# Three tiles of the first feed-forward layer computed together by a bilinear identity

**Profile.** How to read it: one execution, slowest core, us unless ns; L and a number is a source line. 1 busy time by engine, 2 the same in 40 slices (tenths; PEclk the granted TensorE clock), 3 DMA queues, 4 the chain that set the end, 5 groups by cost and what they waited for, 6 DMA issues and landing times.

```text
span 890.2 us, 15753 instructions
## 1 busy us (share of the span) xinstructions
PE 882.3 (99%) x6265; PEld 721.0 (81%) x6265; DVE 456.9 (51%) x757; ACT 393.8 (44%) x786; POOL 318.8 (36%) x408
## 2 busy tenths in 40 slices
PE   8999999999999999999999999999999999999998
PEld 6788888888888887888888877888888888888887
DVE  7745345534462445243225455567566469456541
ACT  6645323332333332333323346556456566455541
POOL 4986325771687169417500003121012220111300
DMA  9653305541544243533460055342053520243000
GB/s 324 198 162 132 101 37 180 180 153 40 182 145 148 88 165 115 175 113 113 182 247 1 0 193 199 126 175 96 1 182 104 182 105 37 89 153 119 26 37 37
DMA packets 42962, 112.20 MB, mean 126 GB/s; under 512 B 3969, under 2 KB 15873, under 8 KB 42881
## 3 DMA queue, kind: packets, MB, share of 16 engines
q1 hardware_dynamic: 38480, 102.49, 33.8%
q10 hardware_dynamic: 4400, 8.65, 2.5%
HBM read 85.04 MB, written 26.08 MB: 125 GB/s over the span
## 4 chain that ended last, share of the span: by engine, by line
PE 97%; DVE 1%; ACT 1%; issue 1%; DMA 0%; DVEq 0%; ACTq 0%
PE up_ps L968 33%; PE acc_ps L1124 22%; PE acc_ps L982 17%; PE att_ps L1038 12%; PE up_ps L1038 7%; PE att_ps L860 2%; PE att_ps L923 1%; PE att_ps L928 1%; PE att_ps L892 1%; PE att_ps L909 1%; PE att_ps L917 1%; ACT A L1200 0%; DVE first_rk L1529 0%; DMA w_u_col<-in_w_u_pairs 0%; DVE first_A L1552 0%
## 5 line engine op out<-in xcount | busy, mean ns | idle before, releaser
L968 PE MATMUL up_ps<-x_cut,w_up 128*128 128x512 f32 x1296 | 307.5, 391 | 0.2 <-ACT x_cut L1213 0.2
L968 PEld LDWEIGHTS up_ps<-x_cut,w_up 128*128 128x128 f32 x1296 | 241.8, 188 | 53.0 <-issue 3.0
L827 POOL TENSOR_TENSOR g_cut<-tmp,g_cut 128x512 fp32r<-128x512 f32 x48 | 61.5, 1296 | 353.0 <-ACT g_cut L1414 353.0
L982 PE MATMUL acc_ps<-g_cut,w_down 128*128 128x512 f32 x648 | 157.7, 390 | 0.0
L982 PEld LDWEIGHTS acc_ps<-g_cut,w_down 128*128 128x128 f32 x648 | 121.3, 188 | 26.0 <-issue 0.6
L1722 DVE TENSOR_TENSOR tmp<-tmp,up_ps 128x512 f32<-128x512 f32 x72 | 49.5, 688 | 154.3 <-PE up_ps L968 154.2
L1271 ACT ACTIVATE g_cut<-tmp 128x512 fp32r<-128x512 f32 x72 | 45.5, 632 | 139.4 <-DVE tmp L1722 139.4
L1038 PE MATMUL att_ps<-x_forms_first,w_in_ring 128*128 128x512 f32 x360 | 95.9, 389 | 0.0
L1265 ACT ACTIVATE tmp<-up_ps 128x512 f32<-128x512 f32 x72 | 43.1, 598 | 109.1 <-PE up_ps L968 109.1
L1727 DVE SCALAR_TENSOR_TENSOR g_cut<-tmp,g_cut 128x512 fp32r<-128x512 f32 x72 | 57.4, 797 | 50.3 <-ACT g_cut L1271 50.3
L1124 PE MATMUL acc_ps<-g_cut,w_out_h 128*128 128x512 f32 x324 | 79.8, 389 | 0.0
(11 more groups left out here) (168 smaller groups left out, 1157.7 us busy)
## 6 DMA issues: line engine op xcount, KB each, us to landing
w_in_ring<-w_in_cut_kept SPq DMA_DIRECT2D x45, 640.0 KB, 3.9
nat<-in_natural SPq DMA_DIRECT2D x20, 704.0 KB, 7.2
rkT<-in_rk_turned SPq DMA_DIRECT2D x20, 512.0 KB, 3.8
w_in_cut_kept<-w_in_cut SPq DMA_DIRECT2D x15, 640.0 KB, 7.6
w_out_cut_kept<-w_out_cut SPq DMA_DIRECT2D x16, 384.0 KB, 6.8
layer_out_T<-stage ACTq DMA_DIRECT2D x6, 768.0 KB, 3.4
x_raws<-layer_out_T SPq DMA_DIRECT2D x6, 768.0 KB, 5.5
outT<-stage ACTq DMA_DIRECT2D x5, 768.0 KB, 3.4
```

What stands on the lines that cost most here:

```text
L827: nc.gpsimd.tensor_tensor(out=g_slot(k)[:, LO], in0=held(o), in1=g_slot(k)[:, HI].bitcast(F32), op=ALU.subtract).then_inc(s_low_early, 1)
L968: mm = pe.matmul(up_ps[:, m, :], w_up[i // PB][:, a, m, c, cols], x_cut[:, t % 2, b, c, :], start=(z == 0), stop=(z == len(order) - 1))
L982: mm = pe.matmul(acc_ps[:, j, :], w_down[:, a, i, j * P:(j + 1) * P], g_cut[:, (t * N1 + i) % GR, b, :], start=(i == 0 and z == 0), stop=( ...
```

**Timings so far.**

- time, median of 3 runs: 891.73 us (891.45 to 893.46)
- time of the profiled execution: 891.97 us
- its span: 890.2 us
- TensorE busy: 882.3 us, 99% of the span
- VectorE busy: 456.9 us, 51%
- ScalarE busy: 393.8 us, 44%
- GpSimd busy: 318.8 us, 36%
- chain that ended last: TensorE 97%, VectorE 1%, ScalarE 1%, issue 1%
- granted TensorE clock: 1.00 in every window

**Computes.**

```python
# attention: batch 4, 8 heads, 768 steps, head size 48
for t in range(S):
    cur = einsum('bhd,bhe->bhde', u * k[t], v[t])
    y[t] = einsum('bhd,bhde->bhe', r[t], state + cur)
    state = w * state + einsum('bhd,bhe->bhde', k[t], v[t])
x = y, as 3072 tokens x 384
x = ((x @ w_a) * (x @ w_b)) @ w_out          # layer 1, width 1536
h = x @ w_in                                 # layer 2, width 2048
out = (h * clip(h + 3, 0, 6) / 6) @ w_out2
```

**Patch.** Tiles 0 to 2 of layer 1 stay as they were. Tiles 3 to 5 are now computed together, after the others: for each of 12 blocks (`unit1`) the two up-projections of the three tiles, 18 block products, become 15 products between sums of weight blocks and sums of input blocks. GpSimd makes the weight sums for each unit anew from `w_a` and `w_b` (`in1_sums`), ScalarE cuts off the high parts (`in1_high`), GpSimd the low ones (`in1_low`); they go through the ring of four buffers that layer 2 uses later. ScalarE and VectorE put the products together, and VectorE multiplies the results (`multiply`). One tile's down-projection fills in between the products (`fill1`), the other two follow after the twelve units. The 20 attention chunks are now all beside tiles 0 to 2, and layer 2's weights are prepared there, with the high parts on ScalarE (`in2_high`, `out2_high`). Buffers move; the cut activations have 4 slots (`G_SLOTS`) in place of 6.

```diff
-PERIOD = 7
-PREP = (2, 5)
+PLAIN = 3
+CHUNK_SLOTS = (9, 15, 21, 27, 33) + tuple(33 + (23 * n + 2) // 5 for n in range(1, 16))
-G_SLOTS = 6
+G_SLOTS = 4
...
-        def chunk_of(t, slot, phase):
-            j, rest = divmod(slot - OFFSET - phase, PERIOD)
-            if rest or not 0 <= j < B or t + 1 >= TILES:
-                return None
-            return (t + 1) * B + j
+        def chunk_at(t, slot, after):
+            return next((B + n for n, at in enumerate(CHUNK_SLOTS) if at + after == 3 * N1 * t + slot), None)
...
+        def in1_sums(pool, v):
+            raw = (in1_raw0, in1_raw1)[v % 2]
...
+            pool.wait_ge(s_in1_raw[v % 2], 16 * 2 * (v // 2 + 1))
+            if v > 0:
+                pool.wait_ge(s_in1_ready, 3 * v)
+            in1_step(plus(both(12), raw[:, :, 1], raw[:, :, 2]))
+            in1_step(minus(to(10), a(1), b(1)))
+            pool.wait_ge(s_in1_step, in1_chain[0])
+            in1_step(minus(to(1), to(12), a(0)))
+            in1_step(minus(to(6), a(2), b(0)))
+            pool.wait_ge(s_in1_step, in1_chain[0])
+            in1_step(minus(to(3), b(1), to(1)))
+            plus(to(2), to(1), b(0)).then_inc(s_in1_sum, 1)
+            in1_step(plus(to(7), a(2), b(1)))
+            minus(both(9), flat[:, 0:6:5], twice(b(0))).then_inc(s_in1_sum, 1)
+            minus(both(11), flat[:, 0:6:5], twice(a(2))).then_inc(s_in1_sum, 1)
+
+        def in1_low(pool, n):
+            pool.wait_ge(s_in1_high, n + 1)
+            nc.gpsimd.tensor_tensor(out=ring[:, n % RINGS, :, LO], in0=in1_sum[:, n % 3],
+                                    in1=ring[:, n % RINGS, :, HI].bitcast(F32), op=ALU.subtract).then_inc(s_in1_ready, 1)
...
+        def pool_dense(pool):
+            in1_chain[0] = 0
+            in1_sums(pool, 0)
+            for n in range(3):
+                in1_low(pool, n)
+            for v in range(N1):
+                if v + 1 < N1:
+                    in1_sums(pool, v + 1)
+                    in1_low(pool, 3 * v + 3)
+                    in1_low(pool, 3 * v + 4)
+                low_early(pool, 0, v)
+                if v + 1 < N1:
+                    in1_low(pool, 3 * v + 5)
...
         def tensor_layer1(pe):
-            for t in range(TILES):
+            for t in range(PLAIN):
...
+        def fill1(pe, v, n):
+            if v > 0:
+                down2(pe, 0, v - 1, (n,))
+            else:
+                for z in (2 * n, 2 * n + 1):
+                    down1(pe, PLAIN - 1, N1 - LAG + z // KC, (z % KC,))
+
+        def unit1(pe, v):
+            product1(pe, v, 1)
+            product1(pe, v, 3)
+            product1(pe, v, 10)
+            product1(pe, v, 2)
+            product1(pe, v, 5)
+            product1(pe, v, 9)
+            product1(pe, v, 4)
+            product1(pe, v, 14)
+            product1(pe, v, 7)
+            product1(pe, v, 6)
+            product1(pe, v, 11)
+            product1(pe, v, 12)
+            fill1(pe, v, 0)
+            product1(pe, v, 8)
+            fill1(pe, v, 1)
+            product1(pe, v, 15)
+            fill1(pe, v, 2)
+            product1(pe, v, 13)
+
+        def tensor_triple(pe):
+            for v in range(N1):
+                unit1(pe, v)
+            down2(pe, 0, N1 - 1)
+            for d, until in ((1, N1), (2, N1 - 3)):
+                for n in range(until):
+                    down2(pe, d, n)
...
+        def in1_high(act, n):
+            v, part = divmod(n, 3)
+            act.wait_ge(s_in1_sum, n + 1)
+            act.wait_ge(s_in1_single[part], 16 * (v + 1))
+            if n < RINGS:
+                act.wait_ge(s_y, CHUNKS)
+            else:
+                act.wait_ge(s_prod2, chunk_used(n - RINGS))
+            nc.scalar.activation(ring[:, n % RINGS, :, HI], in1_sum[:, part], ACT.Copy).then_inc(s_in1_high, 1)
...
+        def unit_act1(act, v):
+            copy_s1(act, v)
+            copy_s3(act, v)
+            if v == 0:
+                x1_high(act, 12)
+                x1_high(act, 13)
+            copy_s2(act, v)
+            if v == 0:
+                x1_high(act, 8)
+            copy_s9(act, v)
+            copy_s4(act, v)
+            if v + 1 < N1:
+                in1_high(act, 3 * v + 3)
+            copy_s6(act, v)
+            copy_result(act, v, "f")
+            if v + 1 < N1:
+                in1_high(act, 3 * v + 4)
+                in1_high(act, 3 * v + 5)
+            copy_s8(act, v)
+            copy_result(act, v, "a")
+            high2(act, 0, v)
+            copy_result(act, v, "b")
...
+        def vector_triple(dve):
+            x1_low(dve, 12)
+            x1_low(dve, 13)
+            x1_sum(dve, "8 part")
+            x1_sum(dve, "8")
+            for v in range(N1):
+                sum_d_part(dve, v)
+                sum_b_part(dve, v)
+                if v == 0:
+                    x1_low(dve, 8)
+                sum_f(dve, v)
+                sum_a_part(dve, v)
+                merge(dve, v)
+                sum_c(dve, v)
+                sum_a(dve, v)
+                multiply(dve, v, "c")
+                sum_b(dve, v)
+                sum_d(dve, v)
+                multiply(dve, v, "a")
+                multiply(dve, v, "b")
+            for d in (1, 2):
+                for n in range(N1):
+                    low_late(dve, d, n)
+                    x_works(dve, 0, n + N1 * (d - 1) - PER_PAIR // 2)
```

More of the change, by code:

```diff
@@ L52 @@
 AT_ORDER = {form: n for n, form in enumerate(P_ORDER)}
+P1_ORDER = (1, 3, 10, 2, 5, 9, 4, 14, 7, 6, 11, 12, 8, 15, 13)
+AT1_ORDER = {form: n for n, form in enumerate(P1_ORDER)}
+IN1_FORMS = ((1, 3, 2, 10, 5), (9, 14, 6, 7, 4), (11, 13, 12, 15, 8))
+IN2_FORMS = ((2, 9, 3, 14, 1), (5, 4, 10, 6, 7), (12, 11, 8, 15, 13))
+IN1_PLACE = {form: (part, n) for part, forms in enumerate(IN1_FORMS) for n, form in enumerate(forms)}
+IN2_PLACE = {form: (part, n) for part, forms in enumerate(IN2_FORMS) for n, form in enumerate(forms)}
 BANK_OF = {3: "R", 10: "X", 9: "Y", 1: "L", 11: "Y", 5: "R", 2: "L", 12: "X", 14: "Z", 4: "L", 7: "R", 6: "L",
@@ L74 @@
             (21, 23), (23, 25), (25, 27), (27, 27))
+X1_STEPS = (14, 15, 1, 3, 2, 4, 5, 10, 9, 7, 6, 11, 12, 13, 8)
+X1_AT = {form: n for n, form in enumerate(X1_STEPS)}
+X1_SUMS = ("1", "2+2", "1-2", "4", "5", "7", "6", "11 part", "11", "12 part", "12", "8 part", "8")
+X1_EARLY = (("sum", "1"), ("low", 14), ("sum", "2+2"), ("low", 15), ("sum", "1-2"), ("sum", "4"), ("low", 1), ("low", 3),
+            ("sum", "5"), ("low", 2), ("low", 4), ("low", 5))
+X1_EARLY_SLOT = 86
+X1_LATE_SLOT = 103
+X1_LATE = ((("low", 10), ("sum", "7"), ("sum", "6"), ("low", 9)),
+           (("sum", "11 part"), ("low", 7), ("sum", "11"), ("low", 6)),
+           (("sum", "12 part"), ("low", 11), ("sum", "12")))
+X1_LATE_HIGH = ((10, 9), (7, 6), (11,))
 X_IN = dict(a=7, b=10, c=2, d=14, e=12, f=3)
@@ L369, in bank, with unit, pairs_done, done @@
             return BANKS[places[ROLES.index(role)]]
[L371 to L375, removed]
+        def unit(p, u):
+            return N1 + UNITS * p + u
+        def pairs_done(w):
+            return max(0, (w - N1) // UNITS)
+        def done(w, form):
+            at = (AT1_ORDER if w < N1 else AT_ORDER)[form]
+            return FORMS * w + (PRODUCTS_OF_PAIR - UNITS * FORMS) * pairs_done(w) + at + 1
@@ L431, in x_low_done @@
         def x_low_done(p, form):
-            return FORMS * p + X_AT[form] + 1
+            return FORMS * p + AT_ORDER[form] + 1
         def x_sum_done(p, form):
             return (FORMS - HELD) * p + X_SUMS.index(form) + 1
-        def event_of(t, slot, phase):
-            return next((2 * (B * (t - 1) + j) + n for n in range(2) for j in range(B)
-                         if t >= 1 and t + 1 < TILES and slot == OFFSET + phase + PREP[n] + PERIOD * j), None)
         outT_v = outT.rearrange("(c p) t -> p c t", p=P)
@@ L489, in load_x1 @@
         def load_x1(sp, tile):
-            if tile >= 2:
+            if 2 <= tile < PLAIN:
                 sp.wait_ge(s_ub, N1 * (tile - 1))
@@ L588, in sync_fast @@
             load_rk(sp, B + 1)
-            for t in range(TILES - 1):
+            load_out2_raw(sp, 0)
+            load_out2_raw(sp, 1)
+            load_raw(sp, 0)
+            for t in range(PLAIN):
                 for slot in range(3 * N1):
@@ L625, in sync_general @@
             load_x1(sp, 1)
[L626 to L630, removed]
             load_out2_raw(sp, 0)
             load_out2_raw(sp, 1)
-            sp.wait_ge(s_w_cut, LAYER1)
             load_raw(sp, 0)
[L635 to L643, removed]
+            for t in range(PLAIN):
+                for slot in range(3 * N1):
+                    for m in pieces_at(slot) if t == 0 else ():
+                        if m + STAGES < LAYER1:
+                            load_piece(sp, m + STAGES)
+                    if t == 0 and slot == slot_b(N1 - 1):
+                        sp.wait_ge(s_x_cut, 2 * B)
+                        load_x1(sp, 2)
+                    if t == 1 and slot == 0:
```

(173 more changed lines are left out.)

883 lines of the change are left out of this document (521 added, 362 removed).

**Effect.** The edit cost 10.6% of the run time.

The changed kernel takes 986.31 us (median of 4 runs, 984.35 to 989.54), the kernel before 892.01 us beside it: a ratio of 1.1058, with a 95% interval of 1.1025 to 1.1091. It is 94.3 us slower, where 20 us less had been forecast.

A forecast was written before the change was run, and what follows sets the result against it. The prediction took TensorE to bound the kernel where the change acts: 891.7 - 24.5 = 867.2 us, then 867.2 + 3 + 3 - 2 + 1 gives 872 us, with a range of 865 to 882.

The forecast's parts named there:

- The removed work: On TensorE, 12 column blocks lose three block products in three passes each: 108 matmuls, 36 groups of 0.68 us, 24.5 us.
- Twenty attention chunks beside three tiles for five sit closer on every engine; I count 1 us.: Attention chunks beside tiles 0 to 2: closer packing on every engine was to add 1 us.
- the wrong rival: Three-tile units: GpSimd needs 14.5 us instead of 12.24, TensorE waits 2.3 us in each of 12, near 896 us; slower 0.06.
- 0.3 us of waits in each of 12 units: Three-tile units: waits between GpSimd's dependent steps beside TensorE's 12.24 us were to add 3 us in all.
- The start of the three-tile stage: Switch into the bilinear form: last operand sums and cuts come after the last attention chunk, costing TensorE 3 us.
- layer 2's own start: Start of layer 2: its 2.2 us of idle time should shrink behind 24 plain down blocks, giving 2 us back.

**Why the prediction was wrong.**

The forecast was 872 us, faster; the kernel took 986.31 us, 10.6% slower. The main cause is the order of VectorE's list where the attention chunks stand closer together: the scaling of the next chunk's r and k stood one slot ahead of the chunk (three before), and the own-weight sum, which the next chunk's mask needs, behind the chunk's state update (ahead of it before). TensorE waited 51.9 us for that scaling, and lost more to the slower clock after those waits. With only these two instructions moved earlier, the kernel took 924.65 us, 61.7 us less.

- **The removed work was right.** 108 matmuls at three in 0.68 us are 24.5 us, all on TensorE's path. Stage by stage the two profiles differ by 116.8 us of additions and those 24.5 us, which leaves the 92.3 us between their spans.
- **The step that failed: "Twenty attention chunks beside three tiles for five sit closer on every engine; I count 1 us."** The 1 us had no row behind it and did not ask when each instruction comes up in its engine's list. Room was not short: VectorE was busy 179 us of that stage's 371. The stage took 92.8 us too long. 8.9 us of that are a wait at its end for the next stage's weights; the other 83.9, where 1 us had been counted, are 57.7 us of idle TensorE and 26.2 us of slower steps, with the granted clock at 0.91. VectorE was often idle itself: it waited 58.1 us, in 20 times, at the layer's product for an up-projection that TensorE had yet to make, and in its list the scaling that TensorE would need next stood behind that product.
- **The lead and the distance act together.** In the kernel before, the scaling moved to one slot ahead made 909.68 us of 892.3; the chunks moved from seven slots apart to five, in the old order, made 894.06 of 892.0. The changed kernel with the scaling alone put back to three slots ahead took 949.81, because the mask, held by the own-weight sum, became the next wait. So the scaling alone does not explain the loss; moving it gave back 36.5 us.
- **GpSimd was the wrong rival.** The forecast feared that summing and cutting a unit's weights, which it put at 12.0 us beside a unit of 12.24, would hold TensorE, and counted 0.3 us of waits in each of 12 units (3.6 us, which it rounded to 3). After the first unit no unit waited for it; GpSimd was busy 42.70 of 50 us there, and a 640-column low part took 1.59 us, not the estimated 1.78.
- **The start of the three-tile stage was put at 3 us and cost 14.4 us of waits**, 8.9 and 5.5, as the first unit's weights are loaded and summed only beside and behind the last chunk, and the second's only when the operand cuts are done. The 2 us that layer 2's own start was to give back did not come either: 3.1 us of waiting for its weight ring took the place of the 2.2 us idle before. (By the program 22 down blocks run ahead of it, not the 24 that the forecast counted.)
- **One term was missing: the addresses.** The ring of weights and one activation slot came to lie 128 bytes past a multiple of 512, and three matmuls stepped by 0.70 us for 0.68. With these two buffers put back to multiples of 512, and nothing moved along that a matmul reads, the kernel took 974.25 us, 12.1 us less.

With order and addresses mended together the kernel took 914.90 us, still 2.5% above the one before. By the old step of 0.2267 us a matmul and the old cost of the chunks, tiles 0 to 2 should take 277.9 us, the three-tile stage 193.8 and layer 2 373.7; in that profile they take 34.3, 10.8 and 2.4 us more, 47.5 in all, against the 24.5 us that the removed matmuls bring. The waits left are 15.7 us before the chunks' weights, 8.1 and 5.5 us in the first unit and 3.5 us for the ring; most of the rest are slower steps, with 0.96 and 0.97 of the clock granted in the first two stages. Two more leads had shrunk with the change and were put back in no run: VectorE's mask stands two slots ahead of its chunk, where it stood three, and GpSimd's preparation of the next chunk's inputs one, where it stood three. So whether the 15.7 us are order or closeness stays open, and so does whether an order exists in which the chunks fit beside three tiles without waits.

**What to carry to other kernels.**

When work is packed closer on a tight engine, count each helper's lead in that engine's slots, and ask what stands ahead of it in its own list; a busy share of half says nothing about either. An instruction that another engine needs soon should not stand behind one that waits for that same engine: here moving two such instructions gave back 61.7 us. After memory is laid out anew, compare the step between matmuls in a stage that the change did not touch.

**What the runs showed of the hardware.**

- The start address of matmul operands showed in the step. In layer 2, with the weight ring 128 bytes past a multiple of 512, three matmuls of 512 columns (operands written as fp32r) stepped by 0.70 us, and by 0.68 us with it at a multiple. Which other offsets cost, and how the ring and the activation slot share the 12.1 us, was not measured.
- The waits cost more than their length. The stage with 66.6 us of idle time lost another 26.2 us; the same 32 small matmuls took 0.90 us after 2.22 us of idle time, at a granted clock of 1.00, and 1.56 us after 6.36, at 0.50. The length of the wait does not settle it alone: after 3.39 us they took 0.90 us with order and addresses mended, and 1.56 us with the order mended alone.
- VectorE's scaling took 1.22 us in some places and 2.01 us in others. In the changed kernel the scalings of about 2.0 us all began while a GpSimd operation was under way. At 200.01 us, where one was within 0.1 us of its end, the scaling took 1.23 us, and a GpSimd product that began 0.06 us behind it took 2.03 us, against 1.02 elsewhere. So in these cases the operation that started later is the longer one; why is not shown.
